# Half products on 64-row halves of TensorE, in steps taken by twos, in a convolution with two feed-forward layers

## The chip, the cores and the metric

One core of one Trainium2 chip runs the whole program: TensorE (matmul, "PE" in the profile, its weight loads "PEld"), VectorE ("DVE"), ScalarE ("ACT"), GpSimd ("POOL") and SyncE ("SP", here the queue of the DMAs). Each engine takes its own instructions in order; semaphores order them against each other. The metric is the time of one execution on the device in microseconds.

## The reference

```python
# attention-like part: x (4, 4096, 192), weight (8, 7): softmax over 7 taps per head,
w = softmax(weight, axis=-1)                     # each head has 24 channels
out[b, s, h, :] = sum_k w[h, k] * x_pad[b, s + k, h, :]      # causal, zero padded by 6
x = out.reshape(16384, 192)
# first layer, w_in (192, 2048), w_out (2048, 192)
h = x @ w_in;  g = h - tanh(h);  x = g @ w_out
# second layer, its own w_in, w_out
h = max(x @ w_in, 0);  return (h * h) @ w_out
```

All inputs and outputs are 32-bit floats.

## The kernel before

**Tiles and steps.** The 16384 tokens are taken in 32 tiles of 512. The hidden 2048 channels of a layer are 16 blocks of 128; a step takes two blocks (`PER_STEP`), so a layer of a tile has 8 steps. The tokens stand in the free dimension, channels on the 128 partitions. `round_of(t)` runs over 16 slots k: slots 0 to 7 are layer 1 of tile t, slots 8 to 15 layer 2 of tile t-1. The first two and the last tile are written out, the others are one hardware loop.

**Split operands.** Matmuls run on a rounded 32-bit type. To keep accuracy every operand is split in a rounded part (hi) and the rest (lo), and products hi x hi, lo x hi, hi x lo are summed. The 192 input channels are 128 main ones and 64 remaining ones. For the main ones a block takes three matmuls (lines 275 to 277). For the 64 remaining ones `a_rest` holds their hi part on rows 0 to 63 and their lo part on rows 64 to 127; `win[:, 2]` holds the weights' hi part twice, `win[:, 3]` their lo part twice. So line 284 gives hi x hi + hi x lo in one matmul of 128 rows, and line 285 gives lo x hi (and lo x lo). A block takes five matmuls of 512 columns into a bank of PSUM, a step ten. `ph` has two steps' banks, step j in `ph[:, j % 2]`; the other four banks, `py`, sum the outputs, and hold the turned x in between (`px`).

**One step.** TensorE makes h in `ph` (`into_hidden`), ScalarE makes tanh or relu of it (`nonlinear`, tile `act`, line 449), VectorE makes g from h and act (`make_g`, lines 608 and 610), ScalarE rounds it to `g_hi` (`round_g`, lines 443 and 462; line 443 is the line of the helper `copy`), VectorE makes `g_lo = g - g_hi` (`low_g`, line 617), and TensorE multiplies `g_hi` and `g_lo` by the output weights (`out_of_hidden_1`, lines 314 to 318, ten matmuls of 512 columns; `out_of_hidden_2`, lines 335 and 337, eight pairs of 384 and 192 columns, with g as the loaded operand). `act`, `g`, `g_hi` and `g_lo` have two buffers.

**Order.** It is written out by hand for each engine. TensorE goes into step k, then out of step k-2, and waits for `g_ready` of step k-2 before it writes into its `ph` again, for `g_lo_ready` before it goes out of a step, and counts `g_used` after it. ScalarE takes `nonlinear(k)`, then extra work of some slots, then `round_g(k)`, which waits for `g_used` of step k-2. VectorE takes `make_g(k)`, extra work, `low_g(k)`. Extra work of ScalarE: in slot 0 `round_mid`, which rounds layer 2's input (`a_hi`, `a_rest`), in slot 1 `copy_res`, in slot 5 `copy_x` (copies of the turned x of the next tile out of PSUM), in slot 9 `copy_mid`, in slot 13 `round_in`, which rounds layer 1's input for the next tile. Extra work of VectorE: in slot 1 `sum_res`, in slot 2 `low_operands` for layer 2, in slots 6, 7, 8, 10, 11, 12 two convolution steps each (line 647), in slot 9 `sum_mid`, in slot 14 `low_operands` for layer 1 (line 623 `a_lo`, line 630 the lower half of `a_rest`). TensorE turns the next tile's x (`turn_x`, lines 347 and 350, six transposes) after the fourth slot's out step. SP's queue loads x two tiles ahead, once `x_turned` says that its buffer is free, and stores a tile's output behind that load.

Of the kernel before, what the change touches and what calls it, by code (L numbers as in the profile page):

```python
# [41 lines left out]
F32 = mybir.dt.float32  # L42
F32R = mybir.dt.float32r
# [4 lines left out]
P = 128  # L48
TILE = 512
REST = 64  # L50
PER_STEP = 2
# [3 lines left out]
def conv_ffn_ffn(nc, x, weight, w_in_1, w_out_1, w_in_2, w_out_2, out):  # L55
# [8 lines left out]
    steps = blocks // PER_STEP  # L64
# [16 lines left out]
    q_steps = steps // quarters  # L81

    with ExitStack() as ctx:
        def sb(name, shape, dtype=F32):
            return ctx.enter_context(nc.sbuf_tensor(name, shape, dtype))
# [6 lines left out]
        win = [sb(f"win{n}", [P, 4, hidden], F32R) for n in (1, 2)]  # L92
# [20 lines left out]
        conv = sb("conv", [P, 2, TILE])  # L113

        a_hi = [sb(f"a{n}_hi", [P, TILE], F32R) for n in (1, 2)]
        a_lo = [sb(f"a{n}_lo", [P, TILE], F32R) for n in (1, 2)]
        a_rest = [sb(f"a{n}_rest", [P, TILE], F32R) for n in (1, 2)]

        act = sb("act", [P, 2, PER_STEP * TILE])
        g = sb("g", [P, 2, PER_STEP * TILE])  # L120
# [3 lines left out]
        mid = sb("mid", [P, 2, TILE])  # L124
# [142 lines left out]

        @block.tensor
        def _(pe):
            def main_products(layer, j, ops):  # L270
                hi, lo, w = a_hi[ops], a_lo[ops], win[layer]
                for b in range(PER_STEP):
                    dst = ph[:, j % 2, b]
                    f = slice((PER_STEP * j + b) * P, (PER_STEP * j + b + 1) * P)
                    nc.tensor.matmul(dst, w[:, 0, f], hi[:], start=True, stop=False)  # L275
                    nc.tensor.matmul(dst, w[:, 1, f], hi[:], start=False, stop=False)  # L276
                    nc.tensor.matmul(dst, w[:, 0, f], lo[:], start=False, stop=False)  # L277

            def rest_products(layer, j, ops):
                rest, w = a_rest[ops], win[layer]  # L280
                for b in range(PER_STEP):
                    dst = ph[:, j % 2, b]
                    f = slice((PER_STEP * j + b) * P, (PER_STEP * j + b + 1) * P)
                    nc.tensor.matmul(dst, w[:, 2, f], rest[:], start=False, stop=False)  # L284
                    mm = nc.tensor.matmul(dst, w[:, 3, f], rest[:], start=False, stop=True)  # L285
                mm.then_inc(h_ready, 1)

            def into_hidden(layer, j, n, split=None, tile=None, ops=None, first_use=False):


                pe.wait_ge(g_ready, n - 1)
                if first_use and j % q_steps == 0:
                    pe.wait_ge(weights_ready, 3 * (layer * quarters + j // q_steps) + 1)
                ops = layer if ops is None else ops
                if split is not None:
                    pe.wait_ge(split, 2 * tile + 1)
                main_products(layer, j, ops)
                if split is not None:
                    pe.wait_ge(split, 2 * tile + 2)
                rest_products(layer, j, ops)  # L300

            def out_of_hidden_1(j, n, first_use=False):

# [37 lines left out]
            def turn_x(t):  # L341


                pe.wait_ge(x_loaded, (t + 1) * (2 * DMA))
                for c in range(chunks):
                    cols = slice(c * P, (c + 1) * P)
                    nc.tensor.transpose(px[:, 0, cols], x_main[:, c, :], ident[:])  # L347
                for c in range(0, chunks, 2):
                    pair = x_rest[:, c:c + 2, :].rearrange("p c d -> p (c d)")
                    mm = nc.tensor.transpose(px[:, 1, (c // 2) * P:(c // 2 + 1) * P], pair, ident[:])  # L350
                mm.then_inc(x_turned, 1)

            def round_of(t, base):


                peeled = isinstance(t, int)
                has_next = not (peeled and t == last)
                for k in range(2, 2 * steps + 2):
                    if peeled and t == 0 and k >= steps:
                        continue  # L360
                    n = base + k
                    if k < steps:
                        into_hidden(0, k, n, first_use=peeled and t == 0)
                    elif k < 2 * steps:
                        split, tile = (mid_split, t - 1) if k == steps else (None, None)
                        into_hidden(1, k - steps, n, split, tile, first_use=peeled and t == 1)
                    else:
                        start_next(t, k - 2 * steps, n)
                    if k - 2 < steps:
                        if k == 2:  # L370
                            if peeled and t == 1:
                                pe.wait_ge(mid_copied, 3)
                                pe.wait_ge(mid_ready, 1)
                            elif not (peeled and t == 0):
                                pe.wait_ge(res_ready, 2 * t - 3)
                        out_of_hidden_1(k - 2, n - 2, first_use=peeled and t == 0)
                    else:
                        after_mid = None
                        if k == steps + 2:
                            if has_next:  # L380
                                pe.wait_ge(x_copied, N_COPIED * (t + 2))
                            else:
                                pe.wait_ge(res_ready, 2 * (t - 1))
                            after_mid = t
                        out_of_hidden_2(k - 2 - steps, n - 2, after_mid, first_use=peeled and t == 1)
                    if k == 4 and has_next and not (peeled and t == 0):
                        if not (peeled and t == 1):
                            pe.wait_ge(res_ready, 2 * (t - 1))
                        else:
                            pe.wait_ge(x_copied, N_COPIED * (t + 1))  # L390
                        turn_x(t + 1)

            def start_next(t, j, n):

                if isinstance(t, int) and t == last:
                    split, tile = (mid_split, last) if j == 0 else (None, None)
                    into_hidden(1, j, n, split, tile, ops=0)
                else:
                    split, tile = (in_split, t + 1) if j == 0 else (None, None)
                    into_hidden(0, j, n, split, tile)  # L400
# [12 lines left out]
            turn_x(1)  # L413
            pe.wait_ge(in_split, 1)
            pe.wait_ge(weights_ready, 1)
            main_products(0, 0, 0)
            main_products(0, 1, 0)
            pe.wait_ge(in_split, 2)
            rest_products(0, 0, 0)
            rest_products(0, 1, 0)  # L420
            pe.wait_ge(taps_ready, 1)
            round_of(0, 0)
            for j in range(2):
                start_next(0, j, steps + j)
                out_of_hidden_1(steps - 2 + j, steps - 2 + j, first_use=True)
            round_of(1, step_1(1))
            with pe.Fori(2, last) as t:
                round_of(t, step_1(t))
            round_of(last, step_1(last))

            base = step_2(last)
            for k in range(2, steps + 2):
                if k < steps:
                    into_hidden(1, k, base + k, ops=0)
                if k == 2:
                    pe.wait_ge(res_ready, 2 * last)
                out_of_hidden_2(k - 2, base + k - 2)


        @block.scalar  # L440
        def _(sc):
            def copy(dst, src, done):
                nc.scalar.activation(dst, src, ACT.Copy).then_inc(done, 1)  # L443
# [60 lines left out]

            def round_in_rest(t):
                sc.wait_ge(conv_step, N_CONV * (t + 1))
                copy(a_rest[0][:], conv[:, 1], in_rounded)

            def round_in(t):
                round_in_main(t)  # L510
# [10 lines left out]
            def round_mid(t, ops=1):  # L521
                sc.wait_ge(mid_copied, 3 * (t + 1))
                sc.wait_ge(mid_ready, t + 1)
                copy(a_hi[ops][:], mid[:, 0], mid_rounded)
                copy(a_rest[ops][:], mid[:, 1], mid_rounded)

            def copy_res(t):

# [73 lines left out]
        def _(ve):  # L602
# [16 lines left out]

            def low_main(ops, full, rounded, split, t):  # L620

                ve.wait_ge(rounded, 2 * t + 1)
                nc.vector.tensor_tensor(a_lo[ops][:], full[:, 0], a_hi[ops][:].bitcast(F32),  # L623
                                        ALU.subtract).then_inc(split, 1)

            def low_rest(ops, full, rounded, split, t):

                ve.wait_ge(rounded, 2 * t + 2)
                second = a_rest[ops][REST:P, :]
                nc.vector.tensor_tensor(second, full[REST:P, 1], second.bitcast(F32),  # L630
                                        ALU.subtract).then_inc(split, 1)

            def low_operands(*which):
# [117 lines left out]
```

## Time and profile before

| | |
|---|---|
| median of 3 runs (lowest to highest) | 2441.2 us (2441.2 to 2442.16) |
| span of the profiled execution, first to last instruction | 2438.6 us |
| outside of that span, against the median | 2.6 us |
| PE busy | 2408.1 us, 11972 matmuls |
| DVE, ACT busy | 1649.7 us, 1326.1 us |

For the profiled execution only its span is listed, so its time is taken as the span and the 2.6 us. Matmuls are pipelined: the recorded duration of one reaches into the next, and the distance between two starts is what one takes of TensorE's time. The busy share of PE is therefore no measure of its pace. A row of the timeline gives the start in us, the duration in us, engine, line, operation, the tile written, the tiles read, and shapes; in brackets stands idle time before it and what ended it.

### The profile page before, as it was taken

Reading aid. Unit: us, or ns where it says so; the run is one execution under the profiler, and the core shown is the slowest. Engines: PE = TensorE matmul, PEld = TensorE weight load, DVE = VectorE, ACT = ScalarE, POOL = GpSimd, SP = SyncE. Lnnn points to the kernel's source line nnn. Section 1 sums busy time; section 2 is a strip of 40 time slices with the busy share of each in tenths; the row PEclk is TensorE's granted clock in tenths of the full one; section 3 lists DMA queues with packets and bytes.
Section 4 is the critical chain, followed back from the end, with each engine's and each line's share of the span. In section 5 each row is a group of like instructions: output and inputs, shape, how many; then the busy total and the mean of one; then the engine's idle time right before and its main releaser. Section 6 shows DMA issues by size and latency. Waiting matters only on the chain.

```text
span 2438.6 us, 31544 instructions
## 1 busy us (share of the span) xinstructions
PE 2408.1 (99%) x11972; PEld 2054.2 (84%) x11972; DVE 1649.7 (68%) x1638; ACT 1326.1 (54%) x1640; POOL 68.1 (3%) x57
## 2 busy tenths in 40 slices
PE   6999999999999999999999999999999999999999
PEld 4788888888888888888888888888888888888888
DVE  8767666667666676666667666766667666666655
ACT  4555555555555555555555555555555555555554
POOL 8200000000000000000000000000000000000000
PEclk9999999999999999999999999999999999999999
DMA  4000000000000000000000000000000000000000
GB/s 126 21 13 1 13 13 13 13 13 0 13 13 13 13 0 13 13 13 13 0 13 13 13 13 13 0 13 13 13 13 0 13 13 13 13 7 11 1 7 14
DMA packets 57377, 32.75 MB, mean 13 GB/s; under 512 B 18448, under 2 KB 55312, under 8 KB 57360
## 3 DMA queue, kind: packets, MB, share of 16 engines
q1 hardware_dynamic: 57360, 32.51, 4.6%
q8 instruction: 12, 0.20, 0.0%
q14 instruction: 5, 0.04, 0.0%
HBM read 19.92 MB, written 12.58 MB: 13 GB/s over the span
## 4 chain that ended last, share of the span: by engine, by line
PE 97%; DVE 2%; ACT 0%; issue 0%; DMA 0%; SPq 0%; DVEq 0%; ACTq 0%
PE py L335 16%; PE ph L275 10%; PE ph L284 10%; PE ph L276 10%; PE ph L277 10%; PE ph L285 10%; PE py L337 7%; PE py L318 5%; PE py L315 5%; PE py L316 5%; PE py L317 5%; PE py L314 5%; DVE conv L647 1%; PE py L347 1%; DVE g_lo L617 1%; PE py L350 0%
## 5 line engine op out<-in xcount | busy, mean ns | idle before, releaser
L617 DVE TENSOR_TENSOR g_lo<-g,g_hi 128x1024 fp32r<-128x1024 f32 x512 | 633.5, 1237 | 368.1 <-ACT g_hi L443 239.0
L449 ACT ACTIVATE act<-ph 128x1024 f32<-128x1024 f32 x512 | 525.7, 1027 | 505.9 <-PE ph L285 505.1
L335 PE MATMUL py<-wout,g_hi 128*128 128x384 f32 x2048 | 597.8, 357 | 0.3 <-DVE g_lo L617 0.3
L337 PE MATMUL py<-wout,g_lo 128*128 128x192 f32 x2048 | 512.5, 250 | 0.0
L610 DVE SCALAR_TENSOR_TENSOR g<-ph,act 128x1024 f32<-128x1024 f32 x256 | 313.6, 1225 | 217.0 <-ACT act L449 217.0
L462 ACT ACTIVATE g_hi<-act 128x1024 fp32r<-128x1024 f32 x256 | 272.3, 1064 | 285.8 <-PE py L337 201.2
L608 DVE TENSOR_TENSOR g<-ph,act 128x1024 f32<-128x1024 f32 x256 | 313.3, 1224 | 168.3 <-ACT act L449 168.3
L275 PE MATMUL ph<-a_hi,win 128*128 128x512 f32 x1024 | 413.4, 404 | 6.1 <-DVE a_lo L623 5.4
L284 PE MATMUL ph<-a_rest,win 128*128 128x512 f32 x1024 | 409.2, 400 | 4.1 <-DVE a_rest L630 4.1
L276 PE MATMUL ph<-a_hi,win 128*128 128x512 f32 x1024 | 407.7, 398 | 0.0
L277 PE MATMUL ph<-a_lo,win 128*128 128x512 f32 x1024 | 406.4, 397 | 0.0
L443 ACT ACTIVATE g_hi<-g 128x1024 fp32r<-128x1024 f32 x256 | 271.2, 1059 | 248.4 <-PE py L318 169.6
L285 PE MATMUL ph<-a_rest,win 128*128 128x512 f32 x1024 | 403.6, 394 | 0.0
L337 PEld LDWEIGHTS py<-wout,g_lo 128*128 128x128 f32 x2048 | 390.6, 191 | 10.7
L335 PEld LDWEIGHTS py<-wout,g_hi 128*128 128x128 f32 x2048 | 385.6, 188 | 12.6 <-DVE g_lo L617 0.5
L647 DVE SCALAR_TENSOR_TENSOR conv<-x_turn,taps_of,conv 128x512 f32<-128x512 f32 x384 | 285.4, 784 | 4.7 <-ACT conv L474 4.4
L284 PEld LDWEIGHTS ph<-a_rest,win 128*128 128x128 f32 x1024 | 193.6, 189 | 53.8 <-DVE a_rest L630 4.6
L277 PEld LDWEIGHTS ph<-a_lo,win 128*128 128x128 f32 x1024 | 193.4, 189 | 44.8
L285 PEld LDWEIGHTS ph<-a_rest,win 128*128 128x128 f32 x1024 | 193.5, 189 | 44.3
L275 PEld LDWEIGHTS ph<-a_hi,win 128*128 128x128 f32 x1024 | 193.3, 189 | 41.5 <-issue 6.1
L276 PEld LDWEIGHTS ph<-a_hi,win 128*128 128x128 f32 x1024 | 194.4, 190 | 34.4
L314 PE MATMUL py<-g_hi,wout 128*128 128x512 f32 x512 | 202.8, 396 | 2.7 <-DVE g_lo L617 2.7
(58 smaller groups left out, 1867.3 us busy)
## 6 DMA issues: line engine op xcount, KB each, us to landing
out_y<-y_out SPq DMA_DIRECT2D x32, 384.0 KB, 3.2
x_main<-in_x SPq DMA_DIRECT2D x32, 256.0 KB, 3.0
x_rest<-in_x SPq DMA_DIRECT2D x32, 128.0 KB, 2.9
raw_out<-in_moe_w_out SPq DMA_DIRECT2D x8, 384.0 KB, 4.4
raw_in<-in_moe_w_in SPq DMA_DIRECT2D x8, 256.0 KB, 3.4
raw_in<-in_moe_w_in SPq DMA_DIRECT2D x16, 128.0 KB, 3.7
taps_raw<-in_weight SPq DMA_DIRECT2D x1, 0.2 KB
```

What stands on the lines that cost most here:

```text
L275: nc.tensor.matmul(dst, w[:, 0, f], hi[:], start=True, stop=False)
L276: nc.tensor.matmul(dst, w[:, 1, f], hi[:], start=False, stop=False)
L277: nc.tensor.matmul(dst, w[:, 0, f], lo[:], start=False, stop=False)
L284: nc.tensor.matmul(dst, w[:, 2, f], rest[:], start=False, stop=False)
L285: mm = nc.tensor.matmul(dst, w[:, 3, f], rest[:], start=False, stop=True)
L314: nc.tensor.matmul(py[:, 0], w[:, f, 0:P], hi, start=first, stop=False)
L335: nc.tensor.matmul(py[:, c, 0:2 * channels], g_hi[:, j % 2, toks], wout[1][:, f, :], start=f == 0, stop=False)
L337: mm = nc.tensor.matmul(py[:, c, 0:channels], g_lo[:, j % 2, toks], wout[1][:, f, 0:channels], start=False, stop=f == blocks - 1)
L449: nc.scalar.activation(act[:, j % 2], src, ACT.Relu if layer else ACT.Tanh).then_inc(act_ready, 1)
L608: ins = nc.vector.tensor_tensor(g[:, j % 2], src, act[:, j % 2], ALU.subtract)
L610: ins = nc.vector.scalar_tensor_tensor(out=g[:, j % 2], in0=src, scalar=0.0, in1=act[:, j % 2], op0=ALU.max, op1=ALU.mult)
L617: nc.vector.tensor_tensor(g_lo[:, j % 2], g[:, j % 2], g_hi[:, j % 2].bitcast(F32), ALU.subtract).then_inc(g_lo_ready, 1)
```

## The change

Line 285's product is done on 64 rows: `half_products` multiplies block 0 on rows 0 to 63 of TensorE's array and block 1 on rows 64 to 127, each with the hi part of the remaining channels, which the new tile `a_twin` holds twice. The two write different banks. The lo x lo part that line 285 also gave is no longer formed. `into_hidden` takes two steps, j and j+1: step j ends with its half products, step j+1 begins with them, so that four of them stand together, with a wait for `g_ready` of step n-1 between the second and the third. Out steps follow by twos. `turn_x` stands ahead of the two out steps of slot 4. ScalarE rounds the remaining channels to `a_twin` (all rows) and to the upper half of `a_rest`; VectorE subtracts `a_twin` and counts three roundings in place of two.

```diff
+        a_twin = [sb(f"a{n}_twin", [P, TILE], F32R) for n in (1, 2)]
...
-            def main_products(layer, j, ops):
+            def main_products(layer, j, ops, start):
...
-                    nc.tensor.matmul(dst, w[:, 0, f], hi[:], start=True, stop=False)
+                    nc.tensor.matmul(dst, w[:, 0, f], hi[:], start=start, stop=False)
...
-            def rest_products(layer, j, ops):
-                rest, w = a_rest[ops], win[layer]
+            def rest_products(layer, j, ops, stop):
                 for b in range(PER_STEP):
-                    dst = ph[:, j % 2, b]
                     f = slice((PER_STEP * j + b) * P, (PER_STEP * j + b + 1) * P)
-                    nc.tensor.matmul(dst, w[:, 2, f], rest[:], start=False, stop=False)
-                    mm = nc.tensor.matmul(dst, w[:, 3, f], rest[:], start=False, stop=True)
-                mm.then_inc(h_ready, 1)
+                    mm = nc.tensor.matmul(ph[:, j % 2, b], win[layer][:, 2, f], a_rest[ops][:], start=False, stop=stop)
+                return mm
+
+            def half_products(layer, j, ops, start, stop):
+                for b in range(PER_STEP):
+                    rows = slice(REST * b, REST * (b + 1))
+                    f = slice((PER_STEP * j + b) * P, (PER_STEP * j + b + 1) * P)
+                    mm = nc.tensor.matmul(ph[:, j % 2, b], win[layer][rows, 3, f], a_twin[ops][rows, :], start=start,
+                                          stop=stop, tile_position=(REST * b, 0))
+                return mm
...
-                if first_use and j % q_steps == 0:
+                if first_use:
                     pe.wait_ge(weights_ready, 3 * (layer * quarters + j // q_steps) + 1)
...
-                main_products(layer, j, ops)
+                main_products(layer, j, ops, True)
                 if split is not None:
                     pe.wait_ge(split, 2 * tile + 2)
-                rest_products(layer, j, ops)
+                rest_products(layer, j, ops, False)
+                half_products(layer, j, ops, False, True).then_inc(h_ready, 1)
+                pe.wait_ge(g_ready, n)
+                half_products(layer, j + 1, ops, True, False)
+                main_products(layer, j + 1, ops, False)
+                rest_products(layer, j + 1, ops, True).then_inc(h_ready, 1)
...
-                for k in range(2, 2 * steps + 2):
+                for k in range(2, 2 * steps + 2, 2):
...
+                    if k == 4 and has_next and not (peeled and t == 0):
+                        if not (peeled and t == 1):
+                            pe.wait_ge(res_ready, 2 * (t - 1))
+                        else:
+                            pe.wait_ge(x_copied, N_COPIED * (t + 1))
+                        turn_x(t + 1)
...
-                        out_of_hidden_1(k - 2, n - 2, first_use=peeled and t == 0)
+                        for j in (k - 2, k - 1):
+                            out_of_hidden_1(j, base + j, first_use=peeled and t == 0)
...
                         out_of_hidden_2(k - 2 - steps, n - 2, after_mid, first_use=peeled and t == 1)
...
+                        out_of_hidden_2(k - 1 - steps, n - 1, None, first_use=peeled and t == 1)
...
-            main_products(0, 0, 0)
-            main_products(0, 1, 0)
+            main_products(0, 0, 0, True)
+            main_products(0, 1, 0, True)
             pe.wait_ge(in_split, 2)
-            rest_products(0, 0, 0)
-            rest_products(0, 1, 0)
+            rest_products(0, 0, 0, False)
+            half_products(0, 0, 0, False, True).then_inc(h_ready, 1)
+            half_products(0, 1, 0, False, False)
+            rest_products(0, 1, 0, True).then_inc(h_ready, 1)
...
-                copy(a_rest[0][:], conv[:, 1], in_rounded)
+                copy(a_twin[0][:], conv[:, 1], in_rounded)
+                copy(a_rest[0][0:REST, :], conv[0:REST, 1], in_rounded)
...
-                copy(a_rest[ops][:], mid[:, 1], mid_rounded)
+                copy(a_twin[ops][:], mid[:, 1], mid_rounded)
+                copy(a_rest[ops][0:REST, :], mid[0:REST, 1], mid_rounded)
...
-                second = a_rest[ops][REST:P, :]
-                nc.vector.tensor_tensor(second, full[REST:P, 1], second.bitcast(F32),
+                ve.wait_ge(rounded, 3 * t + 3)
+                nc.vector.tensor_tensor(a_rest[ops][REST:P, :], full[REST:P, 1], a_twin[ops][REST:P, :].bitcast(F32),
                                         ALU.subtract).then_inc(split, 1)
```

The steps written out by hand at the end of the last tile are taken by twos in the same way.

## Rows read from the trace of the kernel before

**Rows 1.** The page's first part: busy us, share of the span, instructions

```profile
PE 2408.1 (99%) x11972; PEld 2054.2 (84%) x11972; DVE 1649.7 (68%) x1638; ACT 1326.1 (54%) x1640; POOL 68.1 (3%) x57
```

**Rows 2.** One tile's window; the number behind POOL's is the granted clock

```profile
1000.00:1074.80 74.80, 74.80 (x375) 63.92 (x374) 50.73 (x51) 41.21 (x52) 0.00 (x0) 1.00 0.04 11
```

**Rows 3.** Timeline of PE, layer 1, from a step's end to the next

```profile
999.92 0.40 PE L284 MATMUL ph<-a_rest,win 128*128 128x512 f32 x1
...
1002.49 0.39 PE L318 MATMUL py<-g_lo,wout 128*128 128x512 f32 x1
1002.72 0.40 PE L275 MATMUL ph<-a_hi,win 128*128 128x512 f32 x1
```

**Rows 4.** Timeline of PE, layer 2, out of a step

```profile
1038.06 0.36 PE L335 MATMUL py<-wout,g_hi 128*128 128x384 f32 x1
...
1038.34 0.36 PE L335 MATMUL py<-wout,g_hi 128*128 128x384 f32 x1
```

**Rows 5.** Timeline of PE around the transposes, repeated ones merged

```profile
2265.69 0.40 PE L318 MATMUL py<-g_lo,wout 128*128 128x512 f32 x1
2265.92 0.60 PE L347 MATMUL py<-ident,x_main 128*128 128x128 f32 x4
2266.36 0.38 PE L350 MATMUL py<-ident,x_rest 128*128 128x128 f32 x2
2266.49 0.48 PE L275 MATMUL ph<-a_hi,win 128*128 128x512 f32 x1
2266.81 0.39 PE L276 MATMUL ph<-a_hi,win 128*128 128x512 f32 x1
```

**Rows 6.** Waits of PE in the whole run: us in total, times, longest

```profile
PE py L347 <- DMA x_rest<-in_x: 8.9, 2, 8.6
...
PE ph L284 <- DVE a_rest L630: 4.1, 1, 4.1
...
PE py L335 <- DVE g_lo L617: 0.3, 1, 0.3
```

**Rows 7.** Timeline of the weight loads, same stretch as rows 3

```profile
999.92 0.19 PEld L285 LDWEIGHTS ph<-a_rest,win 128*128 128x128 f32 x1
1000.16 0.19 PEld L314 LDWEIGHTS py<-g_hi,wout 128*128 128x128 f32 x1
```

**Rows 8.** Chain that ended last, the end of the first tile's layer 1

```profile
67.24 1.68 DVE a_lo L623
69.06 0.70 PE ph L275
```

**Rows 9.** Groups by line and shape: busy us, mean ns, idle before

```profile
L443 ACT ACTIVATE mid_swap<-py 64x512 f32<-64x512 f32 x64 | 38.0, 593 | 2.8 <-PE py L318 1.3
...
L623 DVE TENSOR_TENSOR a_lo<-conv,a_hi 128x512 fp32r<-128x512 f32 x32 | 23.4, 731 | 0.0
...
L443 ACT ACTIVATE a_rest<-conv 128x512 fp32r<-128x512 f32 x32 | 19.9, 621 | 5.9 <-DVE conv L647 5.9
```

**Rows 10.** A wait of ACT in the whole run

```profile
ACT g_hi L443 <- PE py L318: 169.6, 125, 1.4
```

**Rows 11.** Timeline of ACT around `copy_x`, slot 5 of a tile

```profile
995.92 1.03 ACT L449 ACTIVATE act<-ph 128x1024 f32<-128x1024 f32 x1 [1.86 <-PE ph L285]
...
1000.43 1.04 ACT L443 ACTIVATE g_hi<-g 128x1024 fp32r<-128x1024 f32 x1
1001.50 1.03 ACT L449 ACTIVATE act<-ph 128x1024 f32<-128x1024 f32 x1
```

**Rows 12.** Timeline of DVE in the same place

```profile
1001.58 1.23 DVE L617 TENSOR_TENSOR g_lo<-g,g_hi 128x1024 fp32r<-128x1024 f32 x1 [3.37 <-ACT g_hi L443]
1002.72 1.22 DVE L608 TENSOR_TENSOR g<-ph,act 128x1024 f32<-128x1024 f32 x1
1003.86 1.41 DVE L647 SCALAR_TENSOR_TENSOR conv<-x_turn,taps_of,conv 128x512 f32<-128x512 f32 x2
1005.18 1.22 DVE L617 TENSOR_TENSOR g_lo<-g,g_hi 128x1024 fp32r<-128x1024 f32 x1
```

More of the change, by code:

```diff
@@ L385, in round_of @@
                         out_of_hidden_2(k - 2 - steps, n - 2, after_mid, first_use=peeled and t == 1)
[L386 to L391, printed above, removed]
+                        out_of_hidden_2(k - 1 - steps, n - 1, None, first_use=peeled and t == 1)
             def start_next(t, j, n):
@@ L415, in _ @@
             pe.wait_ge(weights_ready, 1)
-            main_products(0, 0, 0)
-            main_products(0, 1, 0)
+            main_products(0, 0, 0, True)
+            main_products(0, 1, 0, True)
             pe.wait_ge(in_split, 2)
-            rest_products(0, 0, 0)
-            rest_products(0, 1, 0)
+            rest_products(0, 0, 0, False)
+            half_products(0, 0, 0, False, True).then_inc(h_ready, 1)
+            half_products(0, 1, 0, False, False)
+            rest_products(0, 1, 0, True).then_inc(h_ready, 1)
             pe.wait_ge(taps_ready, 1)
             round_of(0, 0)
-            for j in range(2):
-                start_next(0, j, steps + j)
-                out_of_hidden_1(steps - 2 + j, steps - 2 + j, first_use=True)
+            start_next(0, 0, steps)
+            for j in range(steps - 2, steps):
+                out_of_hidden_1(j, j, first_use=True)
             round_of(1, step_1(1))
@@ L431, in _ @@
             base = step_2(last)
-            for k in range(2, steps + 2):
+            for k in range(2, steps + 2, 2):
                 if k < steps:
@@ L436, in _ @@
                     pe.wait_ge(res_ready, 2 * last)
-                out_of_hidden_2(k - 2, base + k - 2)
+                for j in (k - 2, k - 1):
+                    out_of_hidden_2(j, base + j)
         @block.scalar
@@ L620, in low_main @@
             def low_main(ops, full, rounded, split, t):
-                ve.wait_ge(rounded, 2 * t + 1)
+                ve.wait_ge(rounded, 3 * t + 1)
                 nc.vector.tensor_tensor(a_lo[ops][:], full[:, 0], a_hi[ops][:].bitcast(F32),
@@ L626, in low_rest @@
             def low_rest(ops, full, rounded, split, t):
-                ve.wait_ge(rounded, 2 * t + 2)
-                second = a_rest[ops][REST:P, :]
-                nc.vector.tensor_tensor(second, full[REST:P, 1], second.bitcast(F32),
+                ve.wait_ge(rounded, 3 * t + 3)
+                nc.vector.tensor_tensor(a_rest[ops][REST:P, :], full[REST:P, 1], a_twin[ops][REST:P, :].bitcast(F32),
                                         ALU.subtract).then_inc(split, 1)
```

## The prediction

> **What bounds the kernel now.** I read the page first: TensorE is busy 99% of the span, VectorE 68%, ScalarE 54% [rows 1]. A busy TensorE need not be one that works at its pace, so I read next the window of one tile in the middle: 74.80 us, all of it busy, at a granted clock of 1.00, the 2.4 GHz level [rows 2]. Then the single matmuls. In the timeline those of 512 columns start 0.233 us apart: from 999.92 to 1002.49 us, the last products into the hidden layer and all ten out of it, lie 11 distances, 2.57 us. Where the step changes (line 318 to line 275, with satisfied waits between) the distance is the same [rows 3]. In layer 2 a pair of 384 and 192 columns takes 0.285 us [rows 4]. From these the tile can be rebuilt: a step into the hidden layer is 10 x 0.233 = 2.33 us, a step out of it 2.33 us (layer 1) or 8 x 0.285 = 2.28 us (layer 2), six transposes 6 x 0.11 = 0.66 us [rows 5]; 16 x 2.33 + 8 x 2.33 + 8 x 2.28 + 0.66 = 74.9 us against 74.80 measured. So the reader should see a tile in which matmul slots, one after another, are all there is: 32 tiles x 74.8 = 2394 us of the 2438.6 us. PE's own waits in the whole run, seven kinds of 8.9 us down to 0.3 us, sum to some 26 us, single events at the start and one at the end [rows 6]. A change is worth what it does to the number and the spacing of these slots, as long as the other two engines keep up.
>
> **The change, part by part.**
>
> *Half products.* Line 285 (w_lo of the 64 remaining channels) is one full matmul per hidden block, 1024 in all. It becomes a matmul on 64 rows, two of them on the two halves of the array. Per pair of steps four slots, 4 x 0.233 = 0.933 us, become two groups, 0.467 us if a group takes one slot. A row of before with two matmuls on different rows of the array does not exist. Bounds: the second half starts with the first (0), or behind it as every matmul in [rows 3] does (0.233 us each group, nothing saved). Between them lies a second half held up by its weight load: loads alone set the pace of the transposes, 0.11 us apart [rows 5], so the offset would be 0.11 us, once per pair, since the next group keeps the same offset. I take 0: weight loads start while the matmul before them streams [rows 3, 7], and two loads at 0.11 us fit under one slot of 0.233 us. By the Trainium skill (TensorE: Matmul & The Clock Gate, "Measured speedup vs the span model") a matmul more on other rows costs some 4 ns; by that figure the saving would be 0.459 us for a pair, and no run here shows it yet.
>
> *The switch between 128-row and 64-row matmuls.* Twice per pair of steps the array goes from whole to halved and back. The trace has no such row. Lower bound: 0, as at the change from line 318 to line 275, and from line 318 to the transposes of line 347, where two kinds follow each other at 0.23 us [rows 3, 5]. Next value: a matmul is recorded for 0.39 to 0.40 us and its successor starts 0.233 us after it, so 0.165 us of it lies under the successor [rows 3]; if the array has to be empty before it is divided, that part comes into the open. Upper bound: the next weight load also waits for the empty array, and its 0.19 us [rows 7] is added: 0.355 us. I take 0.165 us: the halves sum along different rows than the whole, so what is in flight has a reason to end first, while [rows 7] show that loads do not wait for a matmul to end. The rule that speaks against this change is the Trainium skill's: changing the tiling mode drains the engine, and moving to another tile of the same mode does not (TensorEngine Tiling (Array Packing), "Key Properties"). The page gives no time, and no run here shows it; by its rule the drain stays in the sum below, without it the sum would be 83 us lower.
>
> So per pair 0.467 - 2 x 0.165 = 0.137 us. A switch costs as much as the saving at 0.233 us.
>
> *How many pairs count.* 32 tiles x 2 layers x 4 = 256. In the first tile's layer 1 the chain runs over VectorE's convolution steps, not over TensorE, until 69.06 us [rows 8], so its 4 pairs give nothing: 252 x 0.137 = 34.5 us.
>
> *Copies.* ScalarE now writes `a_twin` (128 x 512, as the old `a_rest` copy, 0.62 us) and the upper half of `a_rest` (as a 64 x 512 copy, 0.59 us) [rows 9]: 0.59 us more, 64 times, 38 us on an engine 54% busy. Layer 2's copies are made in slot 0 and used in slot 8. Layer 1's stand in slot k = 13; `into_hidden` of the next tile follows in k = 16. VectorE's `low_operands` stands behind `make_g(14)`. Counted from the start of pair (14, 15): the first out step of the pair before ended at -2.28 us, `g_hi(12)` starts 0.2 us later, `act(13)` 1.07 us after that, and the copies run to 1.9 us; behind them `g_hi(13)` 1.06, `g_lo(13)` 1.24, `g(14)` 1.23 and the two subtractions at 0.73 us each [rows 9, 12]: 6.9 us. Wanted at 4.2 + 2 x 2.28 = 8.8 us: covered. On the path it lies once, at the start, where TensorE waits for `a_rest` [rows 6]: +0.6 us.
>
> *Pairs of steps.* The order into, out, into, out becomes into, into, out, out. No matmul is added. The new wait is `g_ready >= n` between the two groups of halves: behind it on TensorE stand the second group, the other 8 products of the step and both out steps, for which ScalarE's `h_ready` and `g_used` wait. In ScalarE's queue `act(k+1)` is behind `g_hi(k)`, and this behind `g_used` of step k-2 (ScalarE waits for line 318 already [rows 10]). So `g(k+1)` runs only after the first out step of the pair. Tightest is tile step 5, where ScalarE also copies x. Pair (4, 5) starts at 0; with S for a switch, into ends at 18 x 0.233 + 2S = 4.20 + 2S, the transposes at 4.77 + 2S (I use the 0.57 us from line 347's first start to line 275's in [rows 5]), out(2) at 7.10 + 2S, out(3) at 9.43 + 2S. Pair (6, 7) starts there; pair (8, 9) starts 4.20 + 2S and two outs of 2.33 us later, at 18.3 + 4S, and its second group of halves, which wants `g(7)`, 9 slots and a switch on, at 20.4 + 5S. ScalarE: `g_hi(4)` at 7.32 + 2S, `act(5)` 1.07 us later, then the copies: 4.51 us from `act(5)` to `g_hi(5)` at 12.90 + 2S [rows 11]; VectorE's `g_lo(5)` starts 1.15 us after that, at 14.05 + 2S, and then g_lo 1.14, g 1.14, convolution 1.32, g_lo 1.14 and g 1.23 us (distances of starts in [rows 12], the same place in the old order) end `g(7)` at 20.0 + 2S. It fits by 0.4 us + 3S. I price the wait at 0; were the cover gone (a chain 0.6 us longer, S = 0), 31 x 0.2 = 6 us.
>
> *Moved.* `turn_x` goes ahead of out(2). Its `res_ready` wants `sum_res` of step 1, issued two pairs of into steps and one of out steps earlier; the x load that it releases on SP's queue is used a tile (75 us) later, and `store_y` queued behind it has as long. The wait of out_1(0) for `res_ready` now has two into steps ahead of it instead of one. All 0.
>
> *Sum.* The profiled span is 2438.6 us; the runs have a median of 2441.2 us, 2.6 us more, which I add unchanged. 2441.2 - 34.5 + 0.6 = **2407 us**, 1.4% faster. What a measurement here tells from no change is 0.2%, some 5 us, or 0.02 us per pair.
>
> **Rivals.**
>
> *Free switch.* Different kinds of matmul follow each other without a gap [rows 5], and so do whole and halved ones: 252 x 0.467 = 118 us, 2324 us. Against it: nothing in the trace has halves in it. A switch up to 0.07 us belongs here (2359 us). Chance 0.22.
>
> *Drain and load, the other side.* The load for the divided array waits for the drain and is not under a matmul. With 0.11 us (pace of loads) a switch costs 0.275 us, a pair 2 x 0.275 - 0.467 = 0.083 us more than before: 2463 us. With 0.19 us and 0.11 us of offset 0.353 us more: 2531 us. It decides from 0.233 us per switch. For it: a switch may bar a load as it bars a matmul, and [rows 5] show that a load not fully hidden pushes the next matmul (0.32 us in place of 0.233 us behind the transposes). Against it: [rows 7], loads under matmuls throughout. Chance 0.25.
>
> *Not side by side.* The halves run one after the other: nothing saved, 2442 us with free switches, 2525 us with a drain at each. For it: every matmul in [rows 3] waits its turn. Against it: the two have no rows and no output bank in common. Chance 0.11.
>
> *Another engine binds.* A drop of the pair below 8.9 us brings the 0.4 us margin to an end and the gain is cut to about half of 118 us: 2383 us. Chance 0.04.
>
> **How the numbers follow.** Forecast 0.38, its own range 2380 us (switch 0.11 us) to 2430 us (0.19 us and a small offset). The range to the other cases: down to 2330 us, up to 2490 us; left out are the fully free switch (0.07) and the dearest loads and drained serial halves (0.12). Faster: 0.22 + 0.04 + 0.34 of 0.38 = 0.60. Within 0.2%: 0.08, from a switch near 0.233 us or serial halves with free switches. Slower: 0.32.
>
> **What would show it.** In the after timeline: the two halves of a group start together (0 to 0.11 us apart; 0.233 us is the serial rival). From the last whole rest product to the first half about 0.40 us, and from the last half to the first whole product again 0.40 us; 0.23 us is the free switch, over 0.47 us the slow side. One tile's window 73.7 us. No waits of TensorE on line 608 or 610 (`g`), no more than 1 us more for `a_rest` at the start, clock still 1.00. The forecast is wrong if the switch is not near 0.165 us, if the halves do not overlap, or if waits for `g` appear between the groups.

## The result and the profile after

| | before | after |
|---|---|---|
| median of 3 runs (lowest to highest) | 2441.2 us (2441.2 to 2442.16) | 2424.56 us (2424.28 to 2425.21) |
| span of the profiled execution | 2438.6 us | 2422.3 us |

The ratio is 0.9932, 95% interval 0.9914 to 0.995: faster, by 16.6 us where 34 us were forecast. Over one tile in the middle (1000 to 1074.24 us) the granted clock is 1.00, as before.

In the page's first part TensorE is still busy 99% of the span with the same number of matmuls [rows 1]; only the busy time of the weight loads is clearly less:

```profile
PE 2391.2 (99%) x11972; PEld 1918.4 (79%) x11972; DVE 1619.5 (67%) x1638; ACT 1323.8 (55%) x1704; POOL 67.4 (3%) x57
```

Now one pair of steps in TensorE's timeline (rows merged where two halves start together; line 283 is the old line 284, lines 276 and 277 the old 275 and 276, line 290 the half products). It answers to [rows 3], where every distance is 0.233 us:

```profile
1005.13 0.39 PE L283 MATMUL ph<-a_rest,win 128*128 128x512 f32 x1
1005.45 0.50 PE L290 MATMUL ph<-a_twin,win 64*128 64x512 f32 x2
1005.79 0.39 PE L290 MATMUL ph<-a_twin,win 64*128 64x512 f32 x2
1006.11 0.50 PE L276 MATMUL ph<-a_hi,win 128*128 128x512 f32 x1
1006.44 0.40 PE L277 MATMUL ph<-a_hi,win 128*128 128x512 f32 x1
```

And the weight loads of the same stretch, which answer to [rows 7]; in brackets the time in which the loads stood:

```profile
1005.45 0.30 PEld L290 LDWEIGHTS ph<-a_twin,win 64*128 64x128 f32 x4 [0.36 <-issue]
1006.11 0.19 PEld L276 LDWEIGHTS ph<-a_hi,win 128*128 128x128 f32 x1 [0.36 <-issue]
1006.21 0.19 PEld L277 LDWEIGHTS ph<-a_hi,win 128*128 128x128 f32 x1
```

The reader sees three things. The two halves of a group start together, both at 1005.45 us and the next two both at 1005.79 us. At either switch the next start comes 0.32 us after the one before, 0.09 us more than 0.233 us. And the load for the other mode does not start with the matmul before it, as loads do in [rows 7]; it is recorded at the same time as the matmul that needs it, that matmul lasts 0.50 us in place of 0.39 us, and its successor starts 0.33 to 0.34 us later: another 0.10 us. So a switch costs 0.19 us. From 1005.13 to 1006.44 us there are 1.31 us; six distances, four of them line 285's old slots, were 6 x 0.233 = 1.40 us. The pair is shorter by 0.09 us, not by 0.137 us.

The view of waits says that loads stand like this at each of the 256 pairs (us in total, times, longest); TensorE's own waits answer to [rows 6]:

```profile
PEld ph L276 <- issue: 97.2, 257, 3.4
PEld ph L290 <- issue: 94.5, 256, 0.7
...
PE ph L283 <- DVE a_rest L647: 6.2, 1, 6.2
...
PE ph L290 <- DVE g L626: 1.9, 2, 1.6
```

A tile's time shows in the transposes, which come once per tile. Before, and after, first of tile 2 and of tile 31:

```profile
94.02 0.60 PE L347 MATMUL py<-ident,x_main 128*128 128x128 f32 x4
```

```profile
98.03 0.60 PE L358 MATMUL py<-ident,x_main 128*128 128x128 f32 x4
...
2250.99 0.60 PE L358 MATMUL py<-ident,x_main 128*128 128x128 f32 x4
```

With 2265.92 us of [rows 5] a tile took (2265.92 - 94.02) / 29 = 74.89 us and takes (2250.99 - 98.03) / 29 = 74.24 us: 0.65 us less, 0.081 us a pair. But the first of these tiles begins 4.0 us later. The sum: 29 x 0.65 = 18.9 us won in the loop, 1.4 us behind it, 4.0 us lost ahead of it, 16.3 us in all, the difference of the spans.

Where the 4.0 us start shows on VectorE and GpSimd. After:

```profile
26.20 2.65 DVE L647 TENSOR_TENSOR a_rest<-conv,a_twin 64x512 fp32r<-64x512 f32 x1 [1.22 <-ACT a_rest L459]
```

```profile
25.96 2.34 POOL L256 TENSOR_TENSOR win<-raw_in,win 128x1024 fp32r<-128x1024 f32 x1
```

Before:

```profile
25.72 0.75 DVE L630 TENSOR_TENSOR a_rest<-conv,a_rest 64x512 fp32r<-64x512 f32 x1 [0.70 <-ACT a_rest L443]
```

```profile
26.00 2.69 POOL L255 TENSOR_TENSOR win<-raw_in,win 128x1024 fp32r<-128x1024 f32 x1
```

Before, VectorE's subtraction began 0.28 us ahead of GpSimd's and took 0.75 us. Now one more copy on ScalarE makes it begin 0.24 us behind, and it takes 2.65 us, past the end of GpSimd's at 28.30 us. TensorE waits for it. It ends 2.4 us later than before; that is not yet 4.0 us. The rest comes at the end of the first tile's layer 1. There VectorE waits 0.8 us for `g_hi`, which it did not before, and `a_lo` of the next tile begins with more of a GpSimd subtraction still to run and takes 1.1 us more. After, and before:

```profile
69.28 1.23 DVE L635 TENSOR_TENSOR g_lo<-g,g_hi 128x1024 fp32r<-128x1024 f32 x1 [0.80 <-ACT g_hi L459]
70.42 2.83 DVE L641 TENSOR_TENSOR a_lo<-conv,a_hi 128x512 fp32r<-128x512 f32 x1
69.47 3.24 POOL L256 TENSOR_TENSOR win<-raw_in,win 128x1024 fp32r<-128x1024 f32 x1
```

```profile
67.17 1.75 DVE L623 TENSOR_TENSOR a_lo<-conv,a_hi 128x512 fp32r<-128x512 f32 x1
66.25 2.12 POOL L262 TENSOR_TENSOR wout<-raw_out,wout 128x512 fp32r<-128x512 f32 x1
```

So TensorE starts the next tile at 73.39 us in place of 69.06 us, 4.3 us later, and has won 0.3 us back when it turns tile 2. Its granted clock also stood longer at the lower of its two levels, 1.2 GHz, in the first tile, after the longer wait for `a_rest` (6.2 us against 4.1 us): from 35 to 69 us its mean is 0.84 against 1.00. The chain that ends last runs mostly over VectorE there; whether the clock lengthened the 0.8 us wait was not tested.

### The profile page after: what moved, and what is told of

Its sections match the earlier page's. It is cut to its first block, busy times and chain, and to the rows that moved or that the text cites. A ratio compares the mean times of both kernels' runs of the same rounds, so it can differ in the third digit from the quotient of the medians.

```text
span 2422.3 us, 31608 instructions
## 1 busy us (share of the span) xinstructions
PE 2391.2 (99%) x11972; PEld 1918.4 (79%) x11972; DVE 1619.5 (67%) x1638; ACT 1323.8 (55%) x1704; POOL 67.4 (3%) x57
## 4 chain that ended last, share of the span: by engine, by line
PE 97%; DVE 2%; ACT 0%; issue 0%; DMA 0%; DVEq 0%; ACTq 0%
PE py L346 16%; PE ph L276 12%; PE ph L283 10%; PE ph L278 10%; PE ph L277 10%; PE py L348 7%; PE ph L290 7%; PE py L327 5%; PE py L325 5%; PE py L326 5%; PE py L328 5%; PE py L329 5%; DVE conv L664 1%; PE py L358 1%; DVE g_lo L635 1%; PE py L361 0%
## 5 line engine op out<-in xcount | busy, mean ns | idle before, releaser
L346 PE MATMUL py<-wout,g_hi 128*128 128x384 f32 x2048 | 590.2, 357 | 0.3 <-DVE g_lo L635 0.3
L276 PE MATMUL ph<-a_hi,win 128*128 128x512 f32 x1024 | 437.2, 427 | 4.9 <-DVE a_lo L641 4.1
L277 PE MATMUL ph<-a_hi,win 128*128 128x512 f32 x1024 | 406.6, 397 | 0.0
L283 PE MATMUL ph<-a_rest,win 128*128 128x512 f32 x1024 | 324.3, 398 | 6.2 <-DVE a_rest L647 6.2
L276 PEld LDWEIGHTS ph<-a_hi,win 128*128 128x128 f32 x1024 | 193.2, 189 | 127.2 <-issue 97.2
L283 PEld LDWEIGHTS ph<-a_rest,win 128*128 128x128 f32 x1024 | 193.7, 189 | 54.2 <-DVE a_rest L647 6.7
L325 PE MATMUL py<-g_hi,wout 128*128 128x512 f32 x512 | 205.3, 401 | 0.5 <-DVE g_lo L635 0.5
L327 PE MATMUL py<-g_hi,wout 128*128 128x512 f32 x512 | 202.6, 396 | 0.0
L326 PE MATMUL py<-g_hi,wout 128*128 128x512 f32 x512 | 202.6, 396 | 0.0
```

The costliest lines, as they stand in the source:

```text
L276: nc.tensor.matmul(dst, w[:, 0, f], hi[:], start=start, stop=False)
L283: mm = nc.tensor.matmul(ph[:, j % 2, b], win[layer][:, 2, f], a_rest[ops][:], start=False, stop=stop)
L325: nc.tensor.matmul(py[:, 0], w[:, f, 0:P], hi, start=first, stop=False)
L326: nc.tensor.matmul(py[:, 0], w[:, f, P:2 * P], hi, start=False, stop=False)
L327: nc.tensor.matmul(py[:, 1], w[:, f, 2 * P:2 * channels], hi, start=first, stop=False)
L346: nc.tensor.matmul(py[:, c, 0:2 * channels], g_hi[:, j % 2, toks], wout[1][:, f, :], start=f == 0, stop=False)
```

## The experiments

My theory after the result: a switch between whole and halved array costs 0.19 us, 0.09 us for what is in flight and 0.10 us for a load that isn't hidden; halves do stand side by side; and the order by twos costs nothing once the loop runs. Rivals: that the order costs something per tile, that the price lies in the group of halves and not in the switch, that a 64-row matmul is cheap by itself, and the prediction's own 0.165 us with the load hidden. Each kernel was timed beside the kernel before on the same chip.

| kernel | median | ratio to before (95% interval) | a tile |
|---|---|---|---|
| order by twos, whole products | 2445.29 us | 1.0012 (1.0002 to 1.0021) | 74.89 us |
| groups apart, four switches a pair | 2518.32 us | 1.0313 (1.0296 to 1.033) | 77.18 us |
| both halves on the same rows | 2540.7 us | 1.0406 (1.0389 to 1.0424) | 77.88 us |
| halves in the old order | 2525.52 us | 1.0342 (1.0324 to 1.0359) | 77.44 us |
| part of layer 2 all in halves | 2413.98 us | 0.9887 (0.9872 to 0.9902) | 73.89 us |
| early subtraction | 2421.43 us | 0.9927 (0.9913 to 0.994) | 74.24 us |
| the last two together | 2412.15 us | 0.9879 (0.9863 to 0.9894) | 73.89 us |
| and the first halved steps reordered | 2396.91 us | 0.9822 (0.9808 to 0.9835) | 73.47 us |

The tile's time is the distance of the transposes of tiles 2 and 31, divided by 29, as above; for those from which most follows the rows stand below.

**The order alone.**

```diff
-    mm = nc.tensor.matmul(ph[:, j % 2, b], win[layer][rows, 3, f], a_twin[ops][rows, :], start=start,
-                          stop=stop, tile_position=(REST * b, 0))
+    mm = nc.tensor.matmul(ph[:, j % 2, b], win[layer][:, 3, f], a_rest[ops][:], start=start, stop=stop)
```

> The changed kernel with its order by twos and its copies, but the 64-row products done as full 128-row products again (lo x lo included, as before). Theory (a tile gains 0.65 us by half products less two switches of 0.19 us, and the order costs only at the start): a tile takes 74.89 us as before, the start some 4 us more than before, so 2445 us. Rival (the order by twos itself costs per tile, and the half products gain the planned 0.137 us a pair): a tile takes about 75.3 us, 2459 us.

```profile
94.99 0.60 PE L357 MATMUL py<-ident,x_main 128*128 128x128 f32 x4
...
2266.90 0.60 PE L357 MATMUL py<-ident,x_main 128*128 128x128 f32 x4
```

(2266.90 - 94.99) / 29 = 74.89 us, the tile of before to the last digit shown. Taking steps by twos costs nothing in the loop, and all that a tile gains comes from the half products less their switches. Its runs fall into two lots, one of 2441.9 us, the profiled one, and nine of 2445.1 to 2446.0 us; in the profiled one VectorE's subtraction took 0.90 us, ahead of GpSimd's, and tile 2 turned only 1.0 us later than before. The kernel before is not free of the second lot: beside this kernel 3 of its 13 runs took 2445.4 to 2446.8 us. The start varies from run to run, and in this kernel its longer form is the usual one.

**Two switches more in a pair.**

```diff
-    main_products(layer, j, ops, True)
-    ...
-    half_products(layer, j, ops, False, True).then_inc(h_ready, 1)
+    half_products(layer, j, ops, True, False)
+    main_products(layer, j, ops, False)
+    rest_products(layer, j, ops, True).then_inc(h_ready, 1)
     pe.wait_ge(g_ready, n)
-    half_products(layer, j + 1, ops, True, False)
-    main_products(layer, j + 1, ops, False)
-    rest_products(layer, j + 1, ops, True).then_inc(h_ready, 1)
+    main_products(layer, j + 1, ops, True)
+    rest_products(layer, j + 1, ops, False)
+    half_products(layer, j + 1, ops, False, True).then_inc(h_ready, 1)
```

> The changed kernel with the half products of step j at the start of the pair and those of step j+1 at its end, so four switches a pair instead of two, each between the same kinds. Theory (a switch costs 0.19 us, 0.09 us for what is in flight and 0.10 us for a weight load that is not hidden): 252 x 2 x 0.19 = 96 us more than the changed kernel, 2520 us. Rival (the price lies in the group of half matmuls, not in the switch): within 10 us of 2425 us. Rival of the prediction (0.165 us, load hidden): 2508 us.

```profile
100.08 0.66 PE L356 MATMUL py<-ident,x_main 128*128 128x128 f32 x4
...
2338.31 0.66 PE L356 MATMUL py<-ident,x_main 128*128 128x128 f32 x4
```

77.18 us a tile, 2.94 us more than after, for 16 switches more: 0.184 us each. The total, 2518.3 us, lies 2 us under the 2520 us of the theory and 10 us over the 2508 us of the hidden load. With as many half matmuls as in the changed kernel, the price goes with the switches.

**Not side by side.**

```diff
-    rows = slice(REST * b, REST * (b + 1))
+    rows = slice(0, REST)
...
-                          stop=stop, tile_position=(REST * b, 0))
+                          stop=stop, tile_position=(0, 0))
```

> The changed kernel with both half products of a group on rows 0 to 63 (the same values, since both halves hold the same), so they can't stand side by side; switches unchanged. Theory (a group of two takes one slot of 0.233 us because they are side by side): 252 x 2 x 0.233 = 117 us more than the changed kernel, 2542 us. Rival (a 64-row matmul is cheaper by itself): less than 60 us more.

The four half matmuls of a pair, merged, and the next whole product:

```profile
1001.95 1.19 PE L290 MATMUL ph<-a_twin,win 64*128 64x512 f32 x4
1003.07 0.50 PE L276 MATMUL ph<-a_hi,win 128*128 128x512 f32 x1
```

From the first half to the next whole product 1.12 us, where it was 1006.11 - 1005.45 = 0.66 us: two slots of 0.233 us more. The transposes of tiles 2 and 31:

```profile
99.37 0.60 PE L358 MATMUL py<-ident,x_main 128*128 128x128 f32 x4
...
2357.88 0.60 PE L358 MATMUL py<-ident,x_main 128*128 128x128 f32 x4
```

A tile takes 3.64 us more, 16 groups at 0.228 us. A 64-row matmul takes a whole slot; what saves is the second one beside it.

**Halves without twos.** The kernel before, its copies and subtraction changed as in the change, and in each step:

```diff
     nc.tensor.matmul(dst, w[:, 2, f], rest[:], start=False, stop=False)
-    mm = nc.tensor.matmul(dst, w[:, 3, f], rest[:], start=False, stop=True)
+ for b in range(PER_STEP):
+    ...
+    mm = nc.tensor.matmul(ph[:, j % 2, b], w[rows, 3, f], a_twin[ops][rows, :], start=False, stop=True,
+                          tile_position=(REST * b, 0))
```

> The kernel before with half products at the end of each step, in the old order: half products alone, without taking steps by twos. Theory (0.233 us saved a step, two switches of 0.19 us paid a step): 504 x 0.15 = 76 us slower than before, 2517 us. Rival of the prediction (0.165 us a switch): 504 x 0.097 = 49 us slower, 2490 us. Rival (the switch is cheap and the order by twos is what costs): faster than 2425 us.

```profile
99.71 0.60 PE L352 MATMUL py<-ident,x_main 128*128 128x128 f32 x4
...
2345.40 0.60 PE L352 MATMUL py<-ident,x_main 128*128 128x128 f32 x4
```

77.44 us a tile, 2.55 us more than before, 0.16 us a step: 2 x 0.19 - 0.233 = 0.15 us. The total is 2525.5 us, 8 us over the theory's; tile 2 turns at 99.71 us, 5.7 us later than before, and 29 tiles give 74 us. The half products alone make the kernel 3.4% slower; they pay only where two groups share a pair of switches.

**Fewer switches.** If a switch costs 0.19 us, the way on is a longer stay in the halved mode. Layer 2's slots 10 to 15 were written so: every product is two half matmuls side by side on two banks, first rows 0 to 63 to one bank and 64 to 127 to the other, then crosswise. Between the two a wait on TensorE's own count stands, with work on other banks between, in the old order of one step in, one step out. Its core, shortened:

```python
def in_part(j, swap):          # the five operand pairs of a step; the last (lo x hi of the rest) once
    parts = [(0, a_hi[1]), (1, a_hi[1]), (0, a_lo[1]), (2, a_rest[1]), (3, a_twin[1])]
    for i, (part, right) in enumerate(parts[:5 - swap]):
        for half in range(2):
            b, rows = half ^ swap, slice(REST * half, REST * (half + 1))
            ... matmul(ph[:, j % 2, b], w[rows, part, f], right[rows, :], tile_position=(REST * half, 0))
```

> The changed kernel with layer 2's slots 10 to 15 (into steps 2 to 7, out steps 0 to 5) done wholly on 64-row halves, every product as two half matmuls side by side, step after step in the old alternating order; no half goes to a bank that the other has just written without a wait on TensorE's own count. Nothing is left out. Six switches of a tile become two. Theory (0.19 us for each switch, and within halves a slot costs what a whole one does): 31 x 4 x 0.19 = 23 us less than the changed kernel, 2401 us. Rival (twice as many matmuls and loads don't keep the pace of 0.09 us for 192 columns, or the waits on its own count cost a drain each): 2430 us or more.

Timeline of its halved steps:

```profile
1009.96 0.50 PE L300 MATMUL ph<-a_hi,win 64*128 64x512 f32 x2
...
1014.85 0.65 PE L300 MATMUL ph<-a_hi,win 64*128 64x512 f32 x4
...
1019.23 0.65 PE L300 MATMUL ph<-a_hi,win 64*128 64x512 f32 x4
...
1022.11 0.25 PE L300 MATMUL py<-wout,g_lo 64*128 64x192 f32 x2
1022.20 0.36 PE L300 MATMUL py<-wout,g_hi 64*128 64x384 f32 x2
1022.39 0.25 PE L300 MATMUL py<-wout,g_lo 64*128 64x192 f32 x2
1022.48 0.36 PE L300 MATMUL py<-wout,g_hi 64*128 64x384 f32 x2
...
1023.61 0.65 PE L300 MATMUL ph<-a_hi,win 64*128 64x512 f32 x4
```

A halved step takes 4.38 us (1019.23 to 1023.61), which is 9 x 0.233 + 8 x 0.285: nine slots and no switch, and the pairs of 384 and 192 columns keep their 0.28 us though they are twice as many instructions. Yet the kernel gains 10.6 us, not 23 us. The first halved step, 1009.96 to 1014.85 us, takes 4.89 us, of which 0.10 us are the switch's own load. It goes out of layer 2's first step, whose banks 0 and 1 come free late, and I had put its last crosswise group right behind the group that it waits for. The view of waits shows that (line 277 is the first whole product, line 291 the half products of the other pairs, line 300 the halved slots):

```profile
PEld ph L277 <- issue: 68.6, 195, 3.5
PEld ph L291 <- issue: 60.3, 163, 0.7
PEld ph L300 <- issue: 11.3, 31, 0.4
PEld py L300 <- PE py L300: 9.1, 31, 0.3
```

Loads stand 163 + 31 times on the way into halves and 195 times on the way back, in place of 256 and 257. The last row is the crosswise group's wait for TensorE's own count, 0.29 us in each of 31 tiles, most of the 0.4 us that a tile falls short.

**The start.**

```diff
-    ve.wait_ge(rounded, 3 * t + 3)
+    ve.wait_ge(rounded, 3 * t + 2)
...
     pe.wait_ge(split, 2 * tile + 2)
+    pe.wait_ge(in_rounded if split is in_split else mid_rounded, 3 * (tile + 1))
...
     pe.wait_ge(in_split, 2)
+    pe.wait_ge(in_rounded, 3)
```

> The changed kernel where VectorE's subtraction for the lower half of a_rest waits for the copy to a_twin alone, and TensorE waits for the copy to the upper half itself. Theory (of the 4 us lost before the second tile some 2.3 us come from this subtraction falling, 0.5 us later than before, behind a GpSimd subtraction: 2.65 us in place of 0.75 us): it starts before the GpSimd one and takes under 1 us, and the time falls by 2 to 3 us to 2422 us. Rival (the 4 us come from the order by twos in the first tile): 0.5 us less, 2424 us.

```profile
25.72 0.75 DVE L649 TENSOR_TENSOR a_rest<-conv,a_twin 64x512 fp32r<-64x512 f32 x1 [0.69 <-ACT a_twin L461]
```

```profile
93.96 0.60 PE L359 MATMUL py<-ident,x_main 128*128 128x128 f32 x4
```

The subtraction is at its old place again with its old 0.75 us, and tile 2 turns at 93.96 us, as before (94.02 us): in the profiled run all 4.0 us are back. The median fell by 3 us against the changed kernel's, but its five runs go from 2420.5 to 2424.9 us, so the edit does not win each time. The rival, that the order by twos costs the 4 us, falls in this run.

**Both.** The two edits in one kernel.

> Both of these edits in one kernel. Theory: both gains, 2399 us. Rival (the gain of the one eats the other's): no less than the better of the two alone.

2412.15 us, 2 us under the halved kernel and not 2399 us. In its profiled run the subtraction took 0.74 us, but tile 2 turned only at 97.97 us: another instruction of VectorE was slow instead (a `g_lo` at 61.03 us took 3.38 us, where it takes 1.23 us in the loop). The two gains do not simply add; what the start does varies with each shift of it.

**The first halved steps reordered.** Same kernel; in slots 10 and 11 banks 0 and 1 of the first out step are taken behind the first half of the next into step. The order of the calls, not the edit's own lines:

```diff
-  in_part(2, 0); out_part(0, (2, 3), 0); in_part(2, 1); out_part(0, (2, 3), 1)
-  out_part(0, (0, 1), 0); out_part(0, (0, 1), 1); in_part(3, 0)
+  in_part(2, 0); out_part(0, (2, 3), 0); in_part(2, 1); out_part(0, (2, 3), 1)
+  in_part(3, 0); out_part(0, (0, 1), 0); in_part(3, 1); out_part(0, (0, 1), 1)
```

The last argument 1 is the crosswise half; the waits are left out here.

> The last kernel (layer 2's slots 10 to 15 in halves, early subtraction) with another order in the first two of these slots: the first out step's banks 0 and 1 are taken after the first half of the next into step, so that no wait there follows close on what it waits for. Theory (of the 0.77 us a tile that four switches fewer are worth, 0.4 us are lost in the first halved step, which lasts 4.9 us where the others last 4.38 us): a tile takes 73.5 us, 12 us less in all, 2400 us. Rival (the first halved step is long because banks 0 and 1 come free late, whatever the order): 2412 us.

```profile
94.22 0.60 PE L454 MATMUL py<-ident,x_main 128*128 128x128 f32 x4
...
2224.88 0.60 PE L454 MATMUL py<-ident,x_main 128*128 128x128 f32 x4
```

73.47 us a tile, 0.77 us less than after: just four switches at 0.19 us. The lost 0.4 us were the order, not the banks: the 31 waits of line 300 for itself are gone from this kernel's view of waits. At 2396.91 us this kernel is 1.8% faster than the one before, and it computes all that the changed kernel does.

## Why the prediction was half right

*Direction and main term: right.* The half products do save a slot per group: side by side they start together, and on the same rows the kernel loses 0.228 us a group. The predicted 0.467 us a pair stands, and the rival "not side by side" fell. The 4 ns of the Trainium skill (TensorE: Matmul & The Clock Gate, "Measured speedup vs the span model") fit: the two halves are recorded less than 0.01 us apart, both at 1005.45 us.

*The step that failed: "I take 0.165 us".* It took all of a matmul's recorded tail as the price of the drain, and no load, because loads were seen under matmuls throughout. The runs showed 0.19 us, with a load that is not hidden whole; the 0.40 us named as a sign came as 0.32 us, and the rest one distance later. By the recorded starts, what is in flight costs 0.09 us and the load 0.10 us, which is the pace of loads that the side "drain and load" had taken from the transposes [rows 5]. So the mechanism was that rival's, with a smaller sum: 0.19 us, under the 0.233 us from which it loses. How the 0.19 us divide is not shown. The ends of matmuls are modelled, and the old matmul is recorded to 1005.52 us, 0.07 us into the half matmuls. If these take up work only 0.11 us after their recorded start, behind their load, 0.43 us lie between the two: the 0.39 us of the old one, so a drain about as long as predicted, and 0.04 us of load in the open. The experiments test the sum (0.184 us a switch). The Trainium skill's rule that changing the mode drains the engine (TensorEngine Tiling (Array Packing), "Key Properties") agrees with either reading: the next start comes 0.32 us after the one before in place of 0.233 us. With 0.081 us for 0.137 us a pair, 252 pairs give 20.4 us and not 34.5 us: 14 us of the 17.6 us that the forecast was off.

*The start: a term missed.* The extra copy was priced at its own 0.6 us, and the start cost 4.0 us. That is the other 3.4 us. Behind the copy a subtraction lost its place ahead of GpSimd's, which is 2.4 us; the rest came later in the first tile. That the rest follows from the lost place is likely and not shown: with the subtraction at its old place all 4.0 us were back in one profiled run, and in another ("Both") as much was lost elsewhere. I had read the start's wait only as a length, and not what the next instructions met there. The prediction's own sign, no more than 1 us more for `a_rest`, failed: the wait went from 4.1 to 6.2 us.

*The order, waits and copies in the loop: right.* The order alone leaves the tile at 74.89 us, no wait of TensorE for `g` appears outside of the start (1.9 us, twice), and the 38 us of copies are hidden. One reading was empty, though: the 74.80 us "measured" in [rows 2] are the width of the window that was asked for. By its transposes a tile took 74.89 us, which the rebuilt 74.9 us meets.

## What to carry to other kernels

Half matmuls side by side pay when what is saved in one stay in the halved mode exceeds its two switches: here 0.467 us against 0.38 us with two groups together, 0.233 us against 0.38 us with one. Before packing more into a group, ask how long the halved mode can be kept: whole steps written in halves cost the same slots and drop the switches. And a copy that is free in the loop is to be costed again at the start, with all engines that are busy there.

## What the runs showed of the hardware

- A load for the other tiling mode did not start with the last matmul of the old one, as loads do within a mode, but 0.32 us after it: loads stood 0.37 us at a switch (97.2 us in 257 waits, 94.5 us in 256).
- Within the halved mode loads start with the matmul before them again: with six slots in halves, loads of line 300 stood on the 31 ways in and, by the program's own waits, 31 times for the crosswise group. Pairs of 64-row matmuls keep the pace of whole ones down to 192 columns (0.28 us for 384 and 192).
- VectorE's subtraction of two operands took 2.65 us in place of 0.75 us when it began behind a GpSimd subtraction, and ended only after that one had.
